# Attention's fp32 matmuls with the features as stationary operand, issued as two 64-column halves

**Trace summary.** One profiled execution on the slowest core, in us unless ns is written; L12 is line 12 of the kernel. 1 busy time (PEld: TensorE's weight loads), 2 busy tenths in 40 slices (PEclk: granted clock), 3 DMA queues, 4 the chain that ended last, 5 costly groups with the idle time before them and its releaser, 6 DMA issues.

```text
span 866.5 us, 14288 instructions
## 1 busy us (share of the span) xinstructions
PE 833.6 (96%) x5141; PEld 764.4 (88%) x5141; DVE 368.6 (43%) x763; ACT 267.5 (31%) x525; POOL 301.9 (35%) x284
## 2 busy tenths in 40 slices
PE   6999999999399999999999999999999999999996
PEld 6999999999288888788888888898999989899995
DVE  4554567879654444444454445222221212223120
ACT  6666566665232222431222240011111112111111
POOL 3344234342257926990565487101000010000101
PEclk9999999999599999999999999999999999999998
DMA  4633513422266533732333352121001010000000
GB/s 136 200 102 96 189 49 123 146 75 73 71 210 217 173 122 127 286 134 110 122 123 122 123 206 62 26 61 38 25 25 49 13 48 24 36 12 0 37 1 36
DMA packets 47628, 82.96 MB, mean 96 GB/s; under 512 B 9104, under 2 KB 21648, under 8 KB 46800
## 3 DMA queue, kind: packets, MB, share of 16 engines
q1 hardware_dynamic: 32944, 39.25, 14.2%
q10 hardware_dynamic: 10464, 31.46, 10.1%
q0 software_dynamic: 4160, 11.43, 4.1%
HBM read 66.11 MB, written 16.01 MB: 95 GB/s over the span
## 4 chain that ended last, share of the span: by engine, by line
PE 88%; DVE 4%; DMA 4%; POOL 1%; issue 1%; ACT 1%; SPq 0%; POOLq 0%; ACTq 0%; DVEq 0%
PE up L750 9%; PE up L752 9%; PE up L751 9%; PE kv L563 7%; PE hp L695 5%; PE hp L697 5%; PE hp L696 5%; PE yp L719 5%; PE yp L717 5%; PE yp L718 5%; PE nd L615 5%; PE pj L538 2%; PE ht L705 2%; PE op L766 2%; PE op L768 2%; PE op L767 2%
## 5 line engine op out<-in xcount | busy, mean ns | idle before, releaser
L425 POOL TENSOR_TENSOR w<-raw,w 128x512 fp32r<-128x512 f32 x144 | 181.3, 1292 | 86.6 <-ACT w L880 86.6
L880 ACT CAST w<-raw 128x512 fp32r<-128x512 f32 x144 | 80.3, 617 | 191.9 <-DMA raw<-w 164.9
L512 POOL DMA_INDIRECT out<-os_,tag_s x18 | 17.5, 972 | 298.9 <-ACT os_ L986 298.9
L750 PE MATMUL up<-yh,w 128*128 128x384 f32 x288 | 96.8, 336 | 0.9 <-DVE yl L1279 0.9
L752 PE MATMUL up<-yh,w 128*128 128x384 f32 x288 | 96.4, 335 | 0.0
L751 PE MATMUL up<-yl,w 128*128 128x384 f32 x288 | 96.3, 334 | 0.0
L1309 DVE TENSOR_TENSOR m<-up,m 128x384 f32<-128x384 f32 x36 | 20.1, 557 | 174.4 <-PE up L752 174.4
L695 PE MATMUL hp<-w,xh 128*128 x200 | 81.3, 406 | 4.2 <-DVE xl L1234 2.2
L971 ACT COPY m<-up 128x384 f32<-128x384 f32 x36 | 17.4, 482 | 211.0 <-PE up L752 211.0
L717 PE MATMUL yp<-w,hh 128*128 x200 | 80.4, 402 | 0.0
L697 PE MATMUL hp<-w,xh 128*128 x200 | 79.2, 396 | 0.0
(11 more groups left out here) (220 smaller groups left out, 1705.8 us busy)
## 6 DMA issues: line engine op xcount, KB each, us to landing
raw<-w ACTq DMA_DIRECT2D x24, 1024.0 KB, 7.0
raw<-w SPq DMA_DIRECT2D x8, 1024.0 KB, 5.7
ys<-yo SPq DMA_DIRECT2D x25, 256.0 KB, 3.6
raw<-wx ACTq DMA_DIRECT2D x6, 1024.0 KB, 6.2
kr<-kx SPq DMA_DIRECT2D x24, 192.0 KB, 3.0
vs<-v SPq DMA_DIRECT2D x24, 192.0 KB, 2.6
qr<-qx SPq DMA_DIRECT2D x18, 256.0 KB, 2.9
xd<-xo SPq DMA_DIRECT2D x18, 256.0 KB, 2.0
```

The costliest lines, as they stand in the source:

```text
L425: nc.gpsimd.tensor_tensor(half(m, LO)[:, cols], fetched(m)[:, cols], half(m, HI)[:, cols], ALU.subtract).then_inc(w_low, 1)
L750: nc.tensor.matmul(into, up_weight(HI, fm, k, j), yh[odd][:, k, :], start=k == 0, stop=False)
```

**Old kernel.**

| what | value |
|---|---|
| time, median of 3 runs | 868.0 us (866.94 to 873.79) |
| the profiled execution: its own time | 868.26 us |
| the profiled execution: span in the trace | 866.5 us |
| mean granted TensorE clock | 0.984 |
| PE (matmul) busy | 833.6 us, 96% of the span |
| PEld (weight load) busy | 764.4 us, 88% |
| DVE / ACT / POOL busy | 368.6 / 267.5 / 301.9 us |
| chain that ended last, share of PE | 88%; `kv` L563 7%, `nd` L615 5% |

**Reference program.**

```python
def phi(x):                                   # x: (batch 4, heads 8, seq 576, head_dim 64)
    proj = np.einsum('bhsd,df->bhsf', x, w_phi)             # 128 features
    proj = proj - np.max(np.abs(proj), axis=-1, keepdims=True)
    return np.concatenate([np.exp(proj), np.exp(-proj)], axis=-1)
q_p, k_p = (phi(q), phi(k))
kv = np.einsum('bhsf,bhsd->bhfd', k_p, v)
z = np.sum(k_p, axis=2)
num = np.einsum('bhsf,bhfd->bhsd', q_p, kv)
den = np.einsum('bhsf,bhf->bhs', q_p, z)[..., None] + 1e-06
x = (num / den)              # then, as a 2304 x 512 matrix:
# moe:  8 experts, one per token, relu(x @ w1[e]) @ w2[e], scaled by the gate
# moe2: h = max(x @ w1, x @ w2, x @ w3);  return h @ w_out
```

**Modification.** In `accumulate`, `kv_embed` and `numerate`, each matmul with 128 stationary columns becomes two of 64, the first into output partitions 0 to 63 and the second into 64 to 127, one right behind the other. The middle chunk of `numerate`, which was cut already, now alternates between the halves as well.

```diff
+    SIDES = (slice(0, HALF), slice(HALF, P))
 ...
             # accumulate
-                                into = bank[:, sg * 2 * VC:(sg + 1) * 2 * VC]
+                                cols = slice(sg * 2 * VC, (sg + 1) * 2 * VC)
 ...
-                            last = nc.tensor.matmul(into, features, values, start=c == 0 and sg == 0,
-                                                    stop=c == CH - 1, skip_group_check=True)
+                            for rows in SIDES:
+                                last = nc.tensor.matmul(bank[rows, cols], features[:, rows], values,
+                                                        start=c == 0 and sg == 0, stop=c == CH - 1,
+                                                        skip_group_check=True)
 ...
             # kv_embed
-                        last = nc.tensor.matmul(ke[:, n:n + 2 * E], kts[:, b, sg, :], embc[:, u % KD, :],
-                                                start=True, stop=True)
+                        for rows in SIDES:
+                            last = nc.tensor.matmul(ke[rows, n:n + 2 * E], kts[:, b, sg, rows], embc[:, u % KD, :],
+                                                    start=True, stop=True)
 ...
             # numerate
-                halves = [(0 if c < MID else 1, slice(0, P))]
-                if c == MID:
-                    halves = [(0, slice(0, HALF)), (1, slice(HALF, P))]
-                for b, rows in halves:
-                    for i in range(2):
-                        for h in range(2):
-                            into = nd[n % 2][rows, (2 * i + h) * VE:(2 * i + h + 1) * VE]
-                            for sg in range(2):
-                                last = nc.tensor.matmul(into, qp[:, n % 2, sg, 2 * i + h, rows],
+                first_b, second_b = (0 if c <= MID else 1), (0 if c < MID else 1)
+                for i in range(2):
+                    for h in range(2):
+                        cols = slice((2 * i + h) * VE, (2 * i + h + 1) * VE)
+                        for sg in range(2):
+                            for b, rows in zip((first_b, second_b), SIDES):
+                                last = nc.tensor.matmul(nd[n % 2][rows, cols], qp[:, n % 2, sg, 2 * i + h, rows],
                                                         kvs[:, g * KD + 2 * pair + i, b, sg, h * VE:(h + 1) * VE],
                                                         start=sg == 0, stop=sg == 1)
```

More of the change, by code:

```diff
@@ L560, in accumulate @@
                                 b = 0 if c < MID else 1
-                                into = bank[:, (sg * 2 + b) * VC:(sg * 2 + b + 1) * VC]
+                                cols = slice((sg * 2 + b) * VC, (sg * 2 + b + 1) * VC)
                                 values = vs[:, c, h * VC:(h + 1) * VC]
-                            last = nc.tensor.matmul(into, features, values, start=c == 0 and sg == 0,
-                                                    stop=c == CH - 1, skip_group_check=True)
+                            for rows in SIDES:
+                                last = nc.tensor.matmul(bank[rows, cols], features[:, rows], values,
+                                                        start=c == 0 and sg == 0, stop=c == CH - 1,
+                                                        skip_group_check=True)
                     last.then_inc(kv_acc, 1)
```

**Predicted.** The prediction took the tensor engine to bound both attention stages, with VectorE closer in the query stage. Gains of 21 us in the key stage and about 8 in the query stage made 29 us, hence 840 us, range 826 to 886.

**Effect.** Run time went down by 3.3%.

| | before | after |
|---|---|---|
| time, median | 870.9 us (866.94 to 874.0, 4 runs) | 841.4 us (840.45 to 842.91, 4 runs) |
| span of the profiled execution | 866.5 us | 838.8 us |
| first numerator matmul starts (end of the key stage) | 111.8 us | 93.3 us |
| first turn of gathered tokens (`xp`, end of the attention) | 235.0 us | 206.0 us |
| from there to the end | 631.5 us | 632.8 us |

The ratio is 0.9665, 95% interval 0.9612 to 0.9719: faster. Of 29.0 us gained by the end of the attention, 18.5 come from the key stage and 10.5 from the query stage; 1.3 us are given back later.

What follows compares the result with a forecast made beforehand.

Steps and rivals of the forecast that it cites:

- That a whole 128-column load was the limit: Key and numerator products: 16 matmuls take 1.73 and 1.74 us despite different operand widths, so the 128-column load limits them.
- That the two sides overlap: All cut products: different tiles load and multiply in parallel, so 16 pairs take about half of 1.98 us; likeliest case.
- The case in between: Only multiplications overlap, loads stay in line: products keep their old time, 72 steps pay 0.1 to 0.15 us, near 876 us.
- The size of a pair: Key and numerator steps: 16 overlapping pairs take 0.99 us, about half of the cut step's 1.98 us.
- The price of going to half width and back, 0.15 us a step,: Key and numerator steps: 0.15 of the cut step's extra 0.39 us is the price of changing column width and back.
- That ScalarE, at 1.56 us a step, still fits: Key stage: ScalarE's 56.1 us over 36 steps leaves room for a 0.6 us gain a step, 21 us together.
- That VectorE would hold the numerator to 0.2 to 0.3 us a step, 8 us in all,: Query stage: VectorE, busy 84% later on, cuts a gain of at most 0.6 us a step; about 8 us over 36.
- That what follows keeps nearly all of it: After the attention: tensor work in order keeps nearly all of the 29 us gained, giving 840 us.
- The strongest way to the other side, 893 us if the halves share one path,: Numerator steps lose 12 us, key steps 7, wide middle chunks 6; slower by over 1% had chance 0.36.

**Why the prediction was right.**

The prediction was 840 us, and 841.4 us was measured. **The main cause: the tensor engine works on output partitions 0 to 63 and 64 to 127 at the same time, loads and multiplications both, when neighbouring matmuls alternate between the sides.** The products of a key step fell from 1.73 us (16 whole recorded matmuls) to 1.08 us (32 halves). With the same 64-column halves but one side after the other in each step, the kernel took 886.3 us against 869.6 before (ratio 1.0162, 1.0104 to 1.0221). So halving the load alone gains nothing.

The mechanism was forecast; that the total met the measurement within 2 us is luck. The key stage gained 18.5 us where 21 were forecast, and the query stage 10.5 where 8 were.

- **That a whole 128-column load was the limit** (109 ns for each recorded matmul with 73 columns, as much as with 65) was right. By single starts a whole matmul takes 112 ns even with 16 moving columns, and a half one on one side 58 ns.
- **That the two sides overlap** was the assumption on which the forecast stood, taken from the Trainium skill, "TensorEngine Tiling (Array Packing)", Key Properties, which says that tiles can load and multiply in parallel. The traces agree: pairs with 16 columns take 58 ns from start to start, as much as one half alone, and a step's numerator products 1.17 us alternating against 1.98 in line. The case in between, in which only the multiplications overlap and the products keep their old time (876 us), is out by the same rows.
- **The size of a pair.** The forecast took the one kind of step whose products were already cut in the kernel before (32 halves in 1.98 us, in line) and put half of it, 0.99 us, for every step. It was measured as 1.08 us in a key step and 1.17 in a numerator step: the moving columns of one side (0.86 and 0.97 us at 0.83 ns each) and a fixed 0.2 us at the start of a stretch of halves. For a key step 0.99 was near by luck of two errors, 73 columns in place of 65 and no fixed part.
- **The price of going to half width and back, 0.15 us a step,** was mis-sized: it is about 0.33 us in all, of which 0.2 stand inside the products' own time. The cut step of the kernel before hid it, since its one change of side gives back about 0.15 us. Where a step went to half width twice, halving only half of its products, the kernel took 874.3 us (ratio 1.0052, 1.0029 to 1.0074) with key steps of 2.71 us instead of 2.51. With both errors a key step gained 0.53 us instead of 0.6, and the key stage 18.5 us instead of 21.
- **Two terms of the key stage that the forecast put at nothing** nearly cancelled. The product with the expert embeddings gained 0.42 us in each of seven steps (0.85 to 0.43), about 3 us; the eight steps with the doubly wide middle chunk gained about 0.4 us less than the others (1.51 us for their products, not 1.08), about 3 us.
- **That ScalarE, at 1.56 us a step, still fits** came out right from a wrong division: its 56.1 us lie in the window from 21 to 107 us, which holds 31 of the 36 key steps (the first `kv` matmul starts at 11 us), so it is 1.8 us a step. That is still less than the 1.98 us of the new step, but with little to spare.
- **That VectorE would hold the numerator to 0.2 to 0.3 us a step, 8 us in all,** was about right in size: 10.5 us, 0.29 a step. But of the 0.6 us that the forecast saw in a step before this limit, the tensor engine's own work gave only 2.93 - 2.52 = 0.41, or 32 x (2.93 - 2.52) + 4 x (3.32 - 2.52) = 16 us in the stage, so waits took back 6 us and not 13. With the numerator alone changed the query stage lasted 113.0 us, with the key stage changed too 112.7, so the limit lies within the stage. That it is VectorE is in part argued: VectorE is busy 91% of the later stage, and the chain of waits runs through its maxima and centrings, but the tensor engine's own waits are 3.4 us for VectorE's centring and 2.9 us for ScalarE's exponentials. Two of the latter stand in the chain behind a load of queries (3.6 and 4.3 us) that SyncE issues only behind its store of VectorE's `xo`. No run changed VectorE's work.
- **That what follows keeps nearly all of it** was right: 631.5 us before and 632.8 after. Where the 1.3 us went was not pursued; the waits of the expert products for split weights (2.0 us before, 2.8 after) are a part.
- **The strongest way to the other side, 893 us if the halves share one path,** is what the order in line shows: 16.7 us above its before, not 25. It overrated the loss in the query stage, 8.8 us instead of 12; that the longer tensor step is again partly hidden behind VectorE was not tested.

**What to carry to other kernels.**

A product whose stationary load takes longer than its moving columns (here fp32, 128 against 65 or 73) can be cut into two column halves, if neighbours in the program alternate between the two sides. Alternate after every matmul: the same 32 recorded halves of a key step took 1.08 us in turn, 1.48 in stretches of 8 recorded matmuls a side and 1.83 in stretches of 16, as the engine took up only about three recorded matmuls of the other side early. Count the trips: each stretch of halves between whole-width work cost about 0.33 us here, so gather the halves in long stretches; widths mixed inside a step turned the gain into a loss. Then ask what is next; here waits for VectorE and ScalarE took back 6 of 16 us in the query stage.

**What the runs showed of the hardware.**

- Two 64-column loads, both over all 128 rows, run at the same time when they go to different sides: 58 ns a pair from start to start, 58 ns for one alone. The Trainium skill, "TensorE: Matmul & The Clock Gate", The mechanism, says that a load overlaps with matmuls in flight only where their row group differs. Here all rows are the same, and loads overlap with matmuls even on one side: a load alone takes 58 ns there and 65 moving columns take 54 ns, yet a matmul with its load starts every 58 ns. The measurement decides.
- The order of starts across sides is not the program's: three `ke` matmuls began before `kv` matmuls that stand ahead of them (64.61 before 64.66, and so on) in the kernel that does one side after the other over a whole step. The Trainium skill, "TensorE: Matmul & The Clock Gate", The mechanism, calls matmuls monotone in their starts; across the two sides, these records differ.
- A trip to half width and back costs about 0.33 us, in the changed kernel and, twice a step, in the one that halves only half of a key step's products (0.63 us for two). The Trainium skill, "TensorEngine Tiling (Array Packing)", Key Properties, says that changing the tiling mode drains the engine; the trace agrees that the change has a price.
